# Weight splits moved ahead of the activation, and the loads' order in SyncE's queue, in a kernel of attention and two feed-forward layers

### What is the reference?

```python
for t in range(S):                     # S = 768, batch 4, 8 heads of 48
    cur = einsum('bhd,bhe->bhde', u * k_t, v_t)
    y_t = einsum('bhd,bhde->bhe', r_t, state + cur)
    state = w * state + einsum('bhd,bhe->bhde', k_t, v_t)
x = y, as 3072 tokens x 384
h = x @ w_in1;  x = (h * tanh(softplus(h))) @ w_out1      # 384 -> 2048 -> 384
h = x @ w_in2;  out = where(h > 0, h, exp(min(h, 0)) - 1) @ w_out2
```

### What does the change do?

The diff does these things: ScalarE makes the high parts of a step's weight blocks before the step's activations and not after them; VectorE makes their low parts at the end of the same step and not in the next; SyncE issues the load of the third group of the second layer in step 44 and not in 47, and the loads of a step's blocks after it and one step ahead, with the small copies that fill gaps of `x_split` behind them; the load of `w_col` goes out by ScalarE's queue; chunks 2 and 3 load their transposed halves first; two of four key decays come earlier on GpSimd; the branch for weights within bounds becomes the else branch; and TensorE does 6 and 4 warming products in place of 8 and 8.

```diff
-HI_STEP = [-1] * W_BUFS + [_v for _v in sorted(W1_STEPS) for _ in W1_STEPS[_v]] + \
-          [_v for _v in sorted(W2_STEPS) for _ in W2_STEPS[_v]]
...
-            sp.dma_start(w_col[:, :], w).then_inc(pow_in, 16)
             load_N(0)
...
             for n in (2, 3):
+                load_T(n)
                 load_N(n)
-                load_T(n)
                 load_weights(n - 1)
...
             for V in range(2 * ALL):
                 tasks = [slot_task(V, second) for second in range(2)]
-                if tasks[0] and tasks[0][0] == "B" and tasks[0][1] + 2 < N_CHUNKS:
-                    load_chunk(tasks[0][1] + 2)
-                while next_w[0] < len(HI_STEP) and HI_STEP[next_w[0] - W_BUFS] + 1 <= V:
-                    load_weights(next_w[0])
-                    next_w[0] += 1
-                if tasks[1] and tasks[1][0] == "B" and tasks[1][1] + 2 < N_CHUNKS:
-                    load_chunk(tasks[1][1] + 2)
-                for task in tasks:
-                    if task and task[0] == "B" and task[1] % 2:
-                        fill_gaps(sp, task[1] // B, task[1] % B // 2)
+                done = [t[1] for t in tasks if t and t[0] == "B"]
+                for n in done:
+                    if n + 2 < N_CHUNKS:
+                        load_chunk(n + 2)
                 if V == ALL - UNITS:
                     load_x2(0)
                     load_x2(1)
-                if V >= ALL - 1 and (V - (ALL - 1)) % UNITS == 0:
-                    g = (V - (ALL - 1)) // UNITS + 2
+                if V >= ALL - UNITS + 4 and (V - (ALL - UNITS + 4)) % UNITS == 0:
+                    g = (V - (ALL - UNITS + 4)) // UNITS + 2
                     if g < GROUPS:
                         load_x2(g)
+                for _ in W1_STEPS.get(V + 1, []) + W2_STEPS.get(V + 1, []):
+                    if V > 0 and next_w[0] < N_W1 + len(W2_ORDER):
+                        load_weights(next_w[0])
+                        next_w[0] += 1
+                for n in done:
+                    if n % 2:
+                        fill_gaps(sp, n // B, n % B // 2)
...
                 own_product(2)
                 release(0, 0, slow)
                 fill(2)
+                decay_k(0)
+                decay_k(1)
                 own_product(3)
                 fill(3)
-                for n in range(B):
-                    decay_k(n)
+                decay_k(2)
+                decay_k(3)
...
-            with pool.If(all_inside != 0):
-                chunks(slow=False)
-            with pool.Else():
+            with pool.If(all_inside == 0):
                 slow_steps()
                 chunks(slow=True)
+            with pool.Else():
+                chunks(slow=False)
...
             attend(1, with_kv=False)
-            keep_warm(8)
+            keep_warm(6)
             scores(2)
-            keep_warm(8)
+            keep_warm(4)
             first_product(0, half=0)
...
         def _(act):
+            act.dma_start(w_col[:, :], w).then_inc(pow_in, 16)
...
             for V in range(2 * ALL + LAG):
                 i = V % 2
+                for _ in W1_STEPS.get(V, []) + W2_STEPS.get(V, []):
+                    weight_hi(next_w[0])
+                    next_w[0] += 1
                 if V < ALL:
                     act.wait_ge(h_done, V + 1)
...
-                for _ in W1_STEPS.get(V, []) + W2_STEPS.get(V, []):
-                    weight_hi(next_w[0])
-                    next_w[0] += 1
                 g = x2_group_at(V)
...
                 attention_task(slot_task(V, 0))
-                for _ in W1_STEPS.get(V - 1, []):
-                    weight_lo(next_w[0])
-                    next_w[0] += 1
                 if 1 <= V <= ALL:
                     mish(V - 1)
                 attention_task(slot_task(V, 1))
+                for _ in W1_STEPS.get(V, []):
+                    weight_lo(next_w[0])
+                    next_w[0] += 1
```

### What does the profiler show before the change?

The page is one execution under the profiler, slowest core; times in us unless marked ns, Lnnn a source line. Parts: engine busy times, 40 slices in busy tenths (PEclk is TensorE's granted clock), DMA queues, the critical chain, the costliest instruction groups (busy, mean ns, idle before and its releaser), DMA issues.

```text
span 918.6 us, 11719 instructions
## 1 busy us (share of the span) xinstructions
PE 896.1 (98%) x4994; PEld 739.0 (80%) x4994; DVE 482.0 (52%) x492; ACT 371.0 (40%) x367; POOL 209.7 (23%) x151
## 2 busy tenths in 40 slices
PE   7769999999999999999999999999999999999998
PEld 7758878888888888878888888888888888888887
DVE  6468847555464654544346555444445445454443
ACT  1176665565654556565588631021121111110111
POOL 4375435433351453220014510000000000000000
PEclk9879999999999999999999999999999999999999
DMA  6344424111220221120122401000001000000000
GB/s 256 100 152 127 137 73 152 57 58 50 92 102 6 98 93 58 50 93 8 71 68 71 154 35 35 0 35 35 1 35 35 5 30 1 34 1 1 35 1 35
DMA packets 19477, 57.00 MB, mean 62 GB/s; under 512 B 2912, under 2 KB 5344, under 8 KB 19424
## 3 DMA queue, kind: packets, MB, share of 16 engines
q1 hardware_dynamic: 15696, 46.41, 15.1%
q10 hardware_dynamic: 3728, 9.83, 2.9%
HBM read 44.44 MB, written 9.44 MB: 59 GB/s over the span
## 4 chain that ended last, share of the span: by engine, by line
PE 92%; ACT 2%; DVE 2%; issue 1%; DMA 1%; POOL 1%; ACTq 0%; SPq 0%; DVEq 0%; POOLq 0%
PE y_ps L614 42%; PE h_ps L563 31%; PE a_ps L563 11%; PE o_ps L547 2%; PE a_ps L521 2%; PE o_ps L556 2%; DMA att<-in_att 1%; PE a_ps L531 1%; ACT mid L737 1%; DVE g_lo L860 1%; ACT mid L738 0%; DVE g_hi L858 0%; DVE win_lo L851 0%; ACT L745 0%; ACT mid L745 0%
## 5 line engine op out<-in xcount | busy, mean ns | idle before, releaser
L563 PE MATMUL h_ps<-x_split,win_hi 128*128 128x512 f32 (+1 forms) x864 | 269.2, 393 | 8.6 <-DVE win_lo L851 3.6
L614 PE MATMUL y_ps<-g_hi,wout_hi 128*128 128x512 f32 x576 | 226.1, 392 | 0.0
L614 PE MATMUL y_ps<-g_hi,wout_lo 128*128 128x512 f32 x576 | 224.3, 389 | 0.0
L614 PE MATMUL y_ps<-g_lo,wout_hi 128*128 128x512 f32 x576 | 224.2, 389 | 0.0
L858 DVE CAST g_hi<-mid 128x1024 fp32r<-128x1024 f32 x96 | 89.8, 936 | 247.5 <-PE y_ps L614 246.3
L563 PEld LDWEIGHTS h_ps<-x_split,win_hi 128*128 128x128 f32 x864 | 162.0, 191 | 44.8 <-DVE win_lo L851 4.1
L563 PE MATMUL h_ps<-x_split,win_lo 128*128 128x512 f32 (+1 forms) x432 | 168.3, 390 | 0.0
L860 DVE TENSOR_TENSOR g_lo<-mid,g_hi 128x1024 fp32r<-128x1024 f32 x96 | 130.5, 1359 | 3.3
L614 PEld LDWEIGHTS y_ps<-g_hi,wout_hi 128*128 128x128 f32 x576 | 108.1, 188 | 24.7 <-issue 1.7
L614 PEld LDWEIGHTS y_ps<-g_hi,wout_lo 128*128 128x128 f32 x576 | 108.1, 188 | 22.5
L614 PEld LDWEIGHTS y_ps<-g_lo,wout_hi 128*128 128x128 f32 x576 | 108.1, 188 | 22.0
(11 more groups left out here) (100 smaller groups left out, 808.3 us busy)
## 6 DMA issues: line engine op xcount, KB each, us to landing
att<-in_att SPq DMA_DIRECT2D x22, 584.0 KB, 4.9
att<-in_att SPq DMA_DIRECT2D x22, 512.0 KB, 3.7
w_raw<-in_w_in SPq DMA_DIRECT2D x16, 384.0 KB, 3.2
w_raw<-in_w_out SPq DMA_DIRECT2D x16, 384.0 KB, 3.2
x_dram<-mid ACTq DMA_DIRECT2D x6, 768.0 KB, 5.3
att<-x_dram SPq DMA_DIRECT2D x6, 768.0 KB, 4.4
out<-mid ACTq DMA_DIRECT2D x5, 768.0 KB, 3.8
x_split<-x_split SPq DMA_DIRECT2D x66, 32.0 KB, 2.0
```

Of the source, the lines that this page charges most:

```text
L563: m = nc.tensor.matmul(ps, a, b_, start=n == 0, stop=n == len(terms) - 1)
L614: m = nc.tensor.matmul(y_ps[:, o, :], a, b_, start=unit == 0 and t == 0 and j == 0, stop=unit == UNITS - 1 and t == 1 and j == 2, skip_gro ...
```

### What were the times without the change?

| | before |
|---|---|
| time, median of 3 runs | 919.87 us |
| the profiled execution's own time | 920.1 us |
| its span | 918.6 us |
| TensorE matmul busy | 896.1 us (98%) |
| VectorE busy | 482.0 us (52%) |
| ScalarE busy | 371.0 us (40%) |
| GpSimd busy | 209.7 us (23%) |
| mean granted clock | 0.989 |

### Did it help?

The edit cost 2.3% of the run time.

| | before | after |
|---|---|---|
| time, median | 919.87 us | 940.67 us |
| the profiled execution's own time | 920.1 us | 941.83 us |
| its span | 918.6 us | 940.3 us |
| TensorE matmul busy | 896.1 us | 900.1 us |
| mean granted clock | 0.989 | 0.982 |

The ratio of the times is 1.0229, with a 95% interval of 1.0211 to 1.0247: 20.8 us more. TensorE's work is the same but for six warming products, and it is busy 4 us longer, so about 18 of the 21.7 us of span are waits.

The account below looks back on a forecast made before the run. TensorE was taken as nearly gapless behind the start-up (25 to 160 us), so only its new waits move the end much: 919.9 - 1.5 + 8 + 6 + 1.5 = 934 us, between 926 and 942.

Parts of the forecast that it names:

- the front: Kernel start: fewer warming products, first loads 0.4 us sooner and split key decays were to gain 1.5 us.
- between the layers: Step 45's loads, behind the third group's load, delay sigmoid 45: about 6 us stall of product 46, up to 2 us lower clock.
- The main cause: ScalarE's order: splitting both weight blocks before reading the step's result makes sigmoids wait for loads; 8 us early, more between layers.
- Steps 3 to 5: First layer: sigmoids wait for second blocks' loads; first products 4 and 5 come at about 82 and 97, 8 us lost.
- The strongest way to the other side: Second blocks land before ScalarE needs them in both places, leaving only the front's gain: 918.4 us; chance of faster 0.05.

### Why was the prediction right, and where it was off?

The time forecast was 934 us, 926 to 942; it came out at 940.67, inside the range and 6.7 us above its middle, 1.3 us below its upper end. The terms that were missed lie on the same side: in the traces 4.6 us at the front, 1.9 us by unit 8 and 1.4 us between the layers.

**The main cause, right.** ScalarE now makes the high parts of a step's weight blocks before that step's sigmoid, and so waits in order for loads whose results the step doesn't need. With that order (ScalarE's high parts and VectorE's low parts) alone put back, the changed kernel took 922.6 us, against 920.38 us of the kernel before beside it: 18 of 20.8 us are tied to it. The mechanism is a loop through ScalarE, VectorE, SyncE's loads and a raw buffer: the second block's load needs a low part that VectorE makes in the step before, behind the mish, and VectorE there waits for work of ScalarE that stands behind a sigmoid, which itself waits for a block. From step 3 to step 4 the link is the sine, as forecast (VectorE waited 6.62 us for it); from step 2 to step 3 it was the high part of an attention result (4.87 us), which the forecast did not have. From step 4 to step 5 VectorE waited for nothing of ScalarE's. ScalarE waited 30.7 us for weight loads between 55 and 140 us, against 7.6 us before, and its wait reaches TensorE through the copy that frees a bank: 14.4 us of waits in four pieces, 0.3 us before. TensorE is also busy 4.0 us longer, at a lower clock behind the waits (0.982 in the mean, 0.989 before).

**Steps 3 to 5, right in size.** First products 4 and 5 were forecast near 82 and 97; they started at 85.42 and 99.48. Counted from unit 3, whose own start had slipped by 3.1 us, the loss is 7.9 us where 8 were forecast. With only the second block of each step split behind the activations, the waits of steps 3 to 5 were gone and the kernel took 927.35 us: it is the wait for that block and not ScalarE's 0.84 us of copying. Another 1.9 us are lost by unit 8, which the forecast had not counted; unit 8 there waits 2.68 us for the copies that fill the gaps of `x_split`.

**Between the layers, right in mechanism, 1.4 us short.** The forecast was a 6 us stall of first product 46 and 1.5 us of lower clock; it was 7.1 us and 2.3 us (6.39 us instead of 4.08), and units 45 to 47 lost 8.9 us against the kernel before. Two errors partly cancelled in the stall: a weight block sent right behind the 768 KB load took 6.78 us to land, where I had reckoned 3.5 us, but the loads went out earlier than reckoned. The large one left at 503.12 us, which less the 12.9 us by which everything was late is 490.2, where I had 494. With that load put back to step 47 the kernel took 932.59 us and products 45 to 47 ran without a gap. The load needs the moved splits to do harm: in the changed kernel with the splits put back it stays in step 44, and TensorE waits 0.5 us at first product 47, where the kernel before waits 0.35 us.

**The front, wrong.** The step that failed is the gain of 1.5 us, from shorter warming, earlier loads and split key decays; unit 3 started 3.1 us later instead. The turned branch, which the forecast had not priced, took most of it: GpSimd's first work on the chunks came at 12.16 us, and at 7.21 us with the branch put back alone, which made the kernel 3.8 us faster (936.83 us). With it back, the second half of first product 0 started at 42.84 us, 0.3 us before the old 43.16 us, so the rest of the front is worth a fifth of what was claimed at that point. Unit 3 then started at 66.68 us, 0.7 us after the old 65.99, behind a wait of 2.27 us for ScalarE's copy: the moved splits reach TensorE one product sooner than the forecast's product 4. The trace records no waiting cause for the 5 us. The Trainium skill, in "Runtime: NRT & Kernel Launch", section "Instruction fetch mechanics", says that a taken branch whose target isn't in the current two-page window of instructions must wait for a fetch of the target before it goes on. The 5.0 us agree with that in direction; no run here shows the fetch itself.

A second thing at the front: the column of `w` was sent by ScalarE's queue, at nearly the same time as before (1.04 against 1.05 us), but landed later, so VectorE's first power step ran at 5.02 instead of 3.85 us. That is why GpSimd's first work comes at 7.21 us even with the branch put back, and at 5.97 us in the kernel before. The column now shares the start with the large loads that SyncE sends in the same moment; whether that is what delays it was not tried.

**The strongest way to the other side, excluded.** It was that the second blocks land before ScalarE asks for them. They didn't, in either place: ScalarE waited 3.74 and 11.40 us for the second blocks of steps 2 and 3, and 10.07 us for the first block of step 45, with the second landing after it.

**What the forecast didn't see: the changed queue is a help.** With the splits moved and all else as before, the kernel took 944.66 us, more than with the whole change. There the load of step 5 left at 112.43 us, behind a chunk's loads, and ScalarE waited 13.90 us for it; with the changed queue, where a step's weight loads stand ahead of the gap copies and are asked for one step earlier, it left at 103.86 us and the wait was 4.39 us. With the splits alone moved, the low part that this load needs had ended at 101.28 us, so it was the queue that held it. The loss is thus a sum with terms of both signs: moved splits up to 24.8 us alone, the turned branch 3.8 us, the early third load 6 to 8 us on top of the moved splits, and the reordered loads some 13 us back: from unit 3 to unit 8 the kernel with the splits alone loses 22.6 us (78.15 us where the kernel before takes 55.51), and the changed one 9.8 us (65.33). How the 13 us divide between the order and the step earlier was not separated. The two kernels also differ in the front and in the third group's load, and no run had the moved splits and the new queue alone, so the 13 us are read from the traces and not shown by a run.

### What carries over to other kernels?

On an engine that executes in order, work for a later step that waits on a load goes behind what the present step needs: moved ahead, it turns the load's lateness into lateness of everything behind it, and where the load's buffer is freed by that same work the delay can come back in the next step. Before such a move, follow the buffer's release, and look whether the block has landed by the time the engine comes to it: with only the second block of each step put back behind the activations this kernel took 927.35 us, and no first product of steps 3 to 7 waited. The same holds in a queue of loads, where one with an unmet wait holds all behind it (here a weight load left 11 us after its buffer was free), and where a block right behind a large load took 6.78 us to land, against a median of 3.3.

### What was not expected of the hardware?

Which part of an If holds the work that is done was worth 5.0 us on GpSimd's first instruction behind it (12.16 us with the work in the else part, 7.21 us with it in the first) and 3.8 us of the whole time. A 384 KB block sent right behind 768 KB and beside two other blocks took 6.78 us to land, against a median of 3.3 us. After a wait of 7.1 us TensorE's 18 products took 6.39 us instead of 4.08: the granted clock read 0.82 in the mean from 507 to 526 us, so part of that stretch was at 1.2 GHz and the rest at 2.4 GHz; the wait itself was thus only three quarters of what this stall cost (7.1 of 9.4 us).
